# Attention and two feed-forward nets: weights of the later stages kept unsplit in device memory, and early work placed anew

### Which function is being tuned?

```python
# q, k, v: (8, 8, 576, 64); every block of 64 positions attends to itself
scores = scale * q_c @ k_c.T
attn = softmax(scores)                      # over the 64 keys of the block
x = heads_joined(attn @ v_c)                # (4608, 512)
# first net, 512 -> 1536 -> 512
xn = x / sqrt(mean(x * x) + 1e-6) * rms_g
x = (silu(xn @ w_gate) * (xn @ w_val)) @ w_out
# second net, 512 -> 2048 -> 512
h = x @ w_in2
out = (h * clip(h + 3, 0, 6) / 6) @ w_out2
```

### What was edited?

The units of the last three kinds are no longer split before they are stored: the seven sums go to device memory as they are, once, from the buffer in which they were made (`w_raw_b`), and `w_st` is gone. A load brings the unsplit block or slot into the LO half of its place in `wr`; ScalarE then copies it to the HI half and VectorE subtracts that from it in place, at the positions in `SPLIT_AT`. TensorE waits for that subtraction instead of the load. The 16 loads of q and k of a pair of steps are issued one per slot (two per slot for some) instead of all at once. GpSimd's third and fourth sum of x move by two slots, from 10 and 11 to 12 and 13, for all but the first of them. The order of the first steps on ScalarE and GpSimd is changed, with an early activation that loads the table of Exp, and the units 8 to 11 and the first halves of the down stages are placed anew.

```diff
-    wb_dram = nc.dram_tensor("wb_scratch", [P, NO, 2, KB, 256], F32).ap()
-    wc_dram = nc.dram_tensor("wc_scratch", [8, P, NO * 512], F32).ap()
-    wd_dram = nc.dram_tensor("wd_scratch", [P, NO, 2, KC, 256], F32).ap()
+    wb_dram = nc.dram_tensor("wb_scratch", [P, NO, KB, 256], F32).ap()
+    wc_dram = nc.dram_tensor("wc_scratch", [8, P, NO, 256], F32).ap()
+    wd_dram = nc.dram_tensor("wd_scratch", [P, NO, KC, 256], F32).ap()
...
+    def qk_slots(n2):
+        first, each = {5: (8, 2), 6: (20, 2), 7: (31, 2), 8: (39, 2)}.get(n2, (at_slot_of(2 * n2 - 4, SC) + 4, 1))
+        return [first + i // each if i < 14 else first + i - 14 if each == 1 else first + i // each for i in range(16)]
...
+    SPLIT_AT = {(0, 0): ((34, 8), (34, 9)), (0, 1): ((34, 10), (34, 11)), (0, 2): ((35, 9), (35, 10)),
+                (0, 3): ((36, 0), (36, 0)), (0, 4): ((36, 1), (36, 1)), (0, 5): ((36, 2), (36, 2)), (0, 6): ((36, 3), (36, 3)),
+                (1, 0): ((41, 3), (41, 3)), (1, 1): ((41, 4), (41, 4)),
+                (1, 2): ((42, 8), (42, 9)), (1, 3): ((42, 10), (42, 11)), (1, 4): ((43, 8), (43, 9)), (1, 5): ((43, 10), (43, 11)),
+                (1, 6): ((44, 8), (44, 9)), (1, 7): ((44, 10), (44, 11)),
+                (2, 0): ((63, 8), (63, 9)), (2, 1): ((64, 8), (64, 9)), (2, 2): ((66, 0), (66, 0)), (2, 3): ((66, 1), (66, 1)),
+                (2, 4): ((66, 2), (66, 2)), (2, 5): ((66, 3), (66, 3)), (2, 6): ((66, 4), (66, 4))}
...
 # sync queue
+        def stage(u):
+            sp.wait_ge(w_summed, 4 * u + 4)
...
+            sp.dma_start(dst, w_raw_b[:, u % 2]).then_inc(w_staged[u % 2], 16)
...
-                n = woven(m, slot, SC, 3)
-                if n is not None and n % 2 == 0 and n >= 8:
-                    for n2 in {8: (5,), 10: (6,), 12: (7, 8)}.get(n, (n // 2 + 2,)):
-                        if n2 < NN // 2:
-                            load_qk(n2)
+                for n2 in range(5, NN // 2):
+                    load_qk(n2, [i for i in range(16) if qk_slots(n2)[i] == 14 * m + slot])
...
 # TensorE
-                pe.wait_ge(block_loaded[o], 16 * (ph + 1))
+                pe.wait_ge(split_lo, split_no(2 * ph, o))
...
 # ScalarE
+        def splits(m, slot):
+            for ph, i in splits_at(m, slot, 0):
+                act.wait_ge((block_loaded, slot_loaded, block_loaded)[ph][i], (16, 16, 32)[ph])
+                place = split_place(ph, i)
+                act.activation(place[:, HI], place[:, LO].bitcast(F32), ACT.Copy).then_inc(split_hi, 1)
...
+        act.activation(row_sum[:, 0, 0:1], half[:, 0:1], ACT.Exp).then_inc(table_ready, 1)
...
 # VectorE
+        def splits(m, slot):
+            for ph, i in splits_at(m, slot, 1):
+                dve.wait_ge(split_hi, split_no(ph, i))
+                place = split_place(ph, i)
+                dve.tensor_tensor(place[:, LO], place[:, LO].bitcast(F32), place[:, HI].bitcast(F32), ALU.subtract).then_inc(split_lo, 1)
...
 # GpSimd
-                    first = 10 if f == 1 else 8
-                    if first <= slot < first + 4:
-                        x_sum(f, slot - first + 1)
+                    at_slot = {10: XT1, 11: XT2, 12: XT3, 13: XT4} if f == 1 else {8: XT1, 9: XT2, 12: XT3, 13: XT4}
+                    if slot in at_slot:
+                        x_sum(f, at_slot[slot])
...
-        for o in (4, 5, 6):
-            if o == 5:
-                for which in (1, 2, 4, 3):
-                    for st in range(2):
-                        operand_sum(D0 - 1, which, st)
-            pool.wait_ge(prod, prod_no(D0 - 1, 6, 1))
-            load_block(1, o)
+        for which in (1, 2, 4, 3):
+            for st in range(2):
+                operand_sum(D0 - 1, which, st)
+            if which < 3:
+                pool.wait_ge(prod, prod_no(D0 - 1, 6, 1))
+                load_block(1, 4 + which)
```

More of the change, by code:

```diff
@@ L212, in chunked_attention_then_two_ffns @@
     w_lo = sem("w_lo")
+    split_hi = sem("split_hi")
+    split_lo = sem("split_lo")
     w_staged = [sem("w_staged0"), sem("w_staged1")]
@@ L346, in blocks_of, with slot_of, block_of, split_no @@
         return w_raw_b[:, u % 2, PARTS[part]]
-    def parts_to(u, part):
[L349 to L354, removed]
+    def slot_of(i):
+        return wr[:, i * 3584:(i + 1) * 3584].rearrange("p (o l n) -> p o l n", o=NO, l=2)
+    def block_of(ph, o):
+        kn = (KB, KC)[ph]
+        return wr[:, o * 512 * kn:(o + 1) * 512 * kn].rearrange("p (l n) -> p l n", l=2)
+    def split_no(ph, i):
+        return (0, NO, NO + 8)[ph] + i + 1
+    def split_place(ph, i):
+        return slot_of(i).rearrange("p o l n -> p l o n") if ph == 1 else block_of(ph // 2, i)
+    def parts_to(u, part):
+        return slot_of(u % UA2)[:, PARTS[part]]
     def raw_loaded(u):
@@ L406, in chunked_attention_then_two_ffns @@
     for u in range(UB, U_B + 1):
-        m = 21 + 3 * ((u - UB) // 2) if u % 2 == 0 else 22 + 3 * ((u - UB - 1) // 2)
+        m = 20 + 3 * ((u - UB) // 2) if u % 2 == 0 else 21 + 3 * ((u - UB - 1) // 2)
         if u > UB + 1:
[L410 to L415, removed]
+            RAW_AT[u] = (m - 2, 13)
+        SUMS_AT[u] = (m, 9)
+        STAGE_AT[u] = (m, 13)
     def units_at(table, m, slot):
@@ L424, in in_b, with splits_at @@
     def in_b(g, after):
-        return [u for u in range(U_B, UEND) if 7 * (u - U_B) // 2 + after == g]
+        return [u for u in range(U_B + 1, UEND) if 7 * (u - U_B) // 2 + after == g]
+    SPLIT_AT = {(0, 0): ((34, 8), (34, 9)), (0, 1): ((34, 10), (34, 11)), (0, 2): ((35, 9), (35, 10)),
[6 rows of a table added]
+    def splits_at(m, slot, remainder):
+        return [where for where in SPLIT_AT if SPLIT_AT[where][remainder] == (m, slot)]
     block = nc.Block()
@@ L431, in _, with load_qk @@
     def _(sp):
-        def load_qk(n2):
+        def load_qk(n2, parts=range(16)):
             n = 2 * n2
@@ L436, in load_qk @@
             buf, which = (qk_a, qk_b, qk_c)[qk_buf(n)], qk_buf(n)
[L437 to L451, removed]
+            for part in parts:
+                if part == 0 and n2 == 7:
+                    sp.wait_ge(w_lo, part_no(UA2 - 1, 1))
+                elif part == 0 and n2 >= 2:
+                    sp.wait_ge(q_transposed, n if n2 in (5, 6) else n - 2)
+                    sp.wait_ge(k_transposed, n if n2 in (5, 6) else n - 2)
+                i, g, b = part // 8, part // 2 % 4, part % 2
+                e, hf = g // 2, g % 2
+                src, loaded = ((q, q_loaded[which]), (k, k_loaded[which]))[i]
+                by_parity = src[2 * p:2 * p + 4].rearrange("c (j e) (n t) d -> e n t (c j) d", e=2, t=TB)
+                sp.dma_start(buf[g * TB:(g + 1) * TB, i, :].rearrange("t (m b d) -> t b m d", b=CH // TB, d=TB)[:, b],
+                             by_parity[e, t * (CH // TB) + b][:, :, hf * TB:(hf + 1) * TB]).then_inc(loaded, 16)
         def load_v(n):
@@ L486, in load_raw @@
                 sp.wait_ge(attn_done, NN)
+            elif u < UB + 2:
+                sp.wait_ge(w_lo, part_no(u - 2, 1))
             else:
-                sp.wait_ge(w_lo, part_no(u - 2, 1))
+                sp.wait_ge(*staged(u - 2))
             if u < UB or UC <= u < UD:
@@ L497, in load_raw @@
                     sp.dma_start(by_half[:, :, i], src.rearrange("(k p) (h n) -> k p h n", p=P, h=2)[kt + i * kn]).then_inc(w_raw_loaded_b[u % 2], 16)
[L499 to L500 removed]
+        def stage(u):
+            sp.wait_ge(w_summed, 4 * u + 4)
             if u < UC:
[L502 removed]
+                dst = wb_dram[:, :, u - UB, :]
             elif u < UD:
[L504 removed]
+                dst = wc_dram[u - UC]
             else:
[L506 to L508 removed]
+                dst = wd_dram[:, :, u - UD, :]
+            sp.dma_start(dst, w_raw_b[:, u % 2]).then_inc(w_staged[u % 2], 16)
         def operands_of(m, st):
@@ L540, in weights_at @@
                 load_raw(u)
-            for u, part in parts_at(STAGE_AT, m, slot):
-                stage(u, part)
+            for u in units_at(STAGE_AT, m, slot):
+                stage(u)
         def load_half(ph, s, o, i):
@@ L630, in _ @@
                     store_c11_c22(m - 1, 1)
-                if m == B0 - 1 and slot in (8, 9):
-                    load_half(0, 0, 0, slot - 8)
+                if m == B0 - 2 and slot in (3, 4, 5):
+                    load_half(0, 0, (slot - 3) // 2, (slot - 3) % 2)
                 if slot == 11:
@@ L657, in _ @@
                     load_x(12)
[L658 to L662, removed]
+                for u in in_b(g, 1):
+                    stage(u)
+                for u in in_b(g, -3):
+                    if u > U_B + 1:
+                        load_raw(u)
         for m in range(C0, D0):
@@ L679, in _ @@
                     load_x(13 + s)
-                if m == D0 - 1 and slot in (4, 9):
-                    load_half(1, 0, 0, (4, 9).index(slot))
+                if m == D0 - 1 and slot in (4, 6):
+                    load_half(1, 0, 0, (4, 6).index(slot))
         for s in range(NSB):
```

(110 more changed lines are left out.)

36 lines of the change are left out of this document (14 added, 22 removed).

### Where does the old version spend its time?

The page is one execution under the profiler, slowest core; times in us unless marked ns, Lnnn a source line. Parts: engine busy times, 40 slices in busy tenths (PEclk is TensorE's granted clock), DMA queues, the critical chain, the costliest instruction groups (busy, mean ns, idle before and its releaser), DMA issues.

```text
span 1880.7 us, 30146 instructions
## 1 busy us (share of the span) xinstructions
PE 1699.7 (90%) x11367; PEld 1636.5 (87%) x11367; DVE 1016.6 (54%) x1393; ACT 911.4 (48%) x1466; POOL 743.5 (40%) x741
## 2 busy tenths in 40 slices
PE   7776988989899999889999889999999589999996
PEld 4665878888899999889999789999999489999996
DVE  3544665665776666455555365566664354454442
ACT  4564655655565554344444345545654144443441
POOL 4542233244777777321111036777776201110111
PEclk8787989989999999999999989999999789999998
DMA  8444656644446776998888976666659856656662
GB/s 151 106 115 108 150 144 150 148 110 138 141 157 233 237 243 217 358 336 315 302 309 303 365 299 242 218 244 219 214 182 345 329 210 217 213 195 207 204 203 82
DMA packets 359265, 407.27 MB, mean 217 GB/s; under 512 B 202448, under 2 KB 324304, under 8 KB 352976
## 3 DMA queue, kind: packets, MB, share of 16 engines
q1 hardware_dynamic: 347312, 351.86, 57.9%
q0 software_dynamic: 7584, 52.96, 7.7%
q10 hardware_dynamic: 4224, 0.52, 0.2%
HBM read 220.99 MB, written 184.29 MB: 215 GB/s over the span
## 4 chain that ended last, share of the span: by engine, by line
PE 56%; issue 11%; DMA 11%; POOL 6%; ACT 5%; DVE 5%; SPq 3%; POOLq 0%; ACTq 0%; DVEq 0%
PE bx L774 9%; PE by L774 9%; PE bx L775 9%; PE bx L776 9%; PE by L775 9%; PE by L776 9%; DMA hr_b<-h_scratch 8%; DVE hl_b L1345 2%; SPq L507 2%; ACT hl_b L1073 1%; DMA out_dram<-row 1%; POOL wr L1539 1%; DMA u_scratch<-ub 1%; DVE tx L1307 1%; SPq L497 1%
## 5 line engine op out<-in xcount | busy, mean ns | idle before, releaser
L774 PE MATMUL bx<-tx,wr 128*128 128x384 f32 x840 | 293.4, 349 | 11.3 <-DVE ub L1318 4.2
L774 PE MATMUL by<-tx,wr 128*128 128x384 f32 x840 | 291.2, 347 | 8.5 <-DVE vb L1318 4.6
L775 PE MATMUL bx<-tx,wr 128*128 128x384 f32 x840 | 286.0, 340 | 0.0
L776 PE MATMUL bx<-tx,wr 128*128 128x384 f32 x840 | 285.9, 340 | 0.0
L776 PE MATMUL by<-tx,wr 128*128 128x384 f32 x840 | 284.8, 339 | 0.0
L775 PE MATMUL by<-tx,wr 128*128 128x384 f32 x840 | 284.5, 339 | 0.0
L1345 DVE TENSOR_TENSOR hl_d<-hr_d,hl_d 128x1536 fp32r<-128x1536 f32 x84 | 147.3, 1787 | 143.2 <-ACT hl_d L1073 143.2
L1345 DVE TENSOR_TENSOR hl_b<-hr_b,hl_b 128x1152 fp32r<-128x1152 f32 x84 | 115.3, 1382 | 155.4 <-ACT hl_b L1073 154.8
L1073 ACT ACTIVATE hl_d<-hr_d 128x1536 fp32r<-128x1536 f32 x84 | 121.3, 1482 | 130.6 <-PE by L776 90.1
L774 PEld LDWEIGHTS bx<-tx,wr 128*128 128x128 f32 x840 | 161.5, 192 | 16.2 <-DVE ub L1318 4.6
L1620 POOL DMA_DIRECT2D out_dram<-row x72 | 38.0, 533 | 342.7 <-ACT row L1110 325.1
(11 more groups left out here) (154 smaller groups left out, 3920.8 us busy)
## 6 DMA issues: line engine op xcount, KB each, us to landing
hr_d<-u_scratch SPq DMA_DIRECT2D x84, 768.0 KB, 5.5
hr_b<-h_scratch SPq DMA_DIRECT2D x84, 576.0 KB, 7.1
u_scratch<-ut SPq DMA_DIRECT2D x48, 576.0 KB, 3.7
h_scratch<-ht SPq DMA_DIRECT2D x36, 576.0 KB, 4.2
u_scratch<-ub SPq DMA_DIRECT2D x96, 192.0 KB, 3.2
u_scratch<-ub SPq DMA_DIRECT2D x48, 384.0 KB, 2.9
wr<-wc_scratch POOLq DMA_DIRECT2D x8, 1792.0 KB, 13.9
wr<-wd_scratch POOLq DMA_DIRECT2D x7, 2048.0 KB, 10.4
```

The source lines that it names most:

```text
L774: pe.matmul(dst, w_hi, m_hi, start=start, stop=False, skip_group_check=not opens)
L775: pe.matmul(dst, w_hi, m_lo, start=False, stop=False, skip_group_check=not opens)
L776: return pe.matmul(dst, w_lo, m_hi, start=False, stop=stop, skip_group_check=not opens)
```

### How long did it take before?

| | |
|---|---|
| median of 3 runs | 1879.96 us (1879.61 to 1880.14) |
| the profiled execution | 1882.53 us, span 1880.7 us |
| mean granted TensorE clock | 0.951 |
| TensorE busy | 1699.7 us (90%) |
| VectorE, ScalarE, GpSimd busy | 1016.6, 911.4, 743.5 us |
| moved by DMA | 407.27 MB, 217 GB/s |
| high part of a half of 128x1536 on ScalarE (line 1073) | 1482 ns |
| low part of the same on VectorE (line 1345) | 1787 ns |
| load of a block `wr<-wd_scratch` | 2048 KB, median 10.4 us to landing |

### Faster or slower?

The kernel now needs 4.7% less time.

The kernel after takes 1792.72 us (median of 4 runs, 1791.21 to 1795.02) against 1880.05 us for the kernel before in the same comparison: 87.3 us less, a ratio of 0.9534 with a 95% interval of 0.9518 to 0.9551. The profiled execution took 1795.02 us, with a span of 1793.2 us and a mean granted TensorE clock of 0.972.

A forecast was written before the change was run, and what follows sets the result against it. TensorE was taken to set the time, busy 1699.7 of 1880.7 us, with its idle time and lost clock to be won. Gains of 31 + 46 less 15 made 62 us, so 1818 us, range 1790 to 1850.

The forecast's parts named there:

- 31 us in the attention stage: Attention stage and stalls up to 517 us: 15 us, some 12 us and 4 us to be won.
- 46 us at the places where stored weights come in: Two passes over stored weights, with half the bytes stored and loaded: 8, 6, 14 and 18 us to come back.
- 15 us given back for splitting on chip: Copy and subtraction between load and product, three or four blocks exposed at each of three turns: perhaps 15 us lost.
- the queue's traffic beside the burst: Attention stage: GpSimd's sums stand 15.65 us for a store of x in sync queue traffic beside q and k loads.
- The stall at step 3: Attention, 141 to 188 us, TensorE working 28.9 of 47 us: spread loads and later sums to win 15 us.
- the smaller ones: Smaller stalls of the same kind up to 517 us: some 12 us to be won.
- The new order of the first steps: First steps of the kernel: their new order to win 4 us.
- the rule that half of the lost time comes back: Stored weights: half of about 20, 14, 29 and 35 to 39 us lost, clock included, should come back.
- The weights' terms: Gains of 8 us from 752 to 846, 6 up to 1034, 14 up to 1175, 18 at the last turn.
- The strongest way to the slower side: Splits queue ahead of operand halves and evictions; 22 blocks cost 3.3 us each, ending about 1895 us; slower: 0.04.

### Why was the prediction right on the direction and 25 us short on the size?

The change made the kernel 87.3 us faster (1880.05 to 1792.72 us). The forecast was 1818 us with a range of 1790 to 1850: a gain of 62 us, made of 31 us in the attention stage, 46 us at the places where stored weights come in, and 15 us given back for splitting on chip. The time lies at the lower end of that range. Attention came out as forecast, in part by luck; the whole miss is in the weights, where 46 - 15 = 31 us were forecast and 57.1 came.

Stretches are told here by steps, timed from ScalarE's first copy out of the accumulators in each. A turn is the passage from one stage to the next, where stored weights are loaded: the first is at steps 34 to 36, the second at 41 to 44, the last around 66.

**The main cause is the halved traffic of stored weights.** With every weight store and load doubled again in the new kernel, it moved the old 407.27 MB and took 1846.63 us, 53.9 us more. The same bytes cut into twice as many DMAs took 1794.18 us, so it was the bytes and not the number of issues. With the stores alone doubled it took 1812.84 us, 20.1 us more: they hold up the hidden values that come back from device memory for the first down stage, for which ScalarE then waits 123.6 us in place of 90.4. The rest comes by difference from the loads at the turns, which were not doubled alone.

**The rival, the new placement, explains little.** With the traffic doubled and all else as in the new kernel, 52.9 of the 57.1 us were lost again. The 4.2 us left are the placement's gain less what the splits cost, 4 to 6 us, so the placement may be worth 8 to 10 us, an estimate by difference; the old placement with the halved traffic was not run. Nor was the longest hold-up of the old sync queue a matter of placement. It took 17.24 us to issue one weight store (from 1057.64 us), whose low part VectorE had finished at 1053.14 us, with the DMA engines at a share of 1.01, and the loads of hidden values behind it were issued only from 1074.93 us. In the new kernel no issue of that queue takes more than 2.5 us; with the traffic doubled one load of hidden values took 11.87 us to issue at the same turn.

**The second cause is the sync queue in the attention stage, with the order of GpSimd's sums.** With the q and k loads in bursts and the sums of x at their old slots, the new kernel took 1822.13 us, 29.4 us more. The two parts together give 83.3 of the 87.3 us. Of the attention part, bursts alone back cost 19.3 us. The mechanism is the time of issuing: 32 loads of 64 KB kept the queue for 18.3 us (150.28 to 168.61 us), and the store of x that GpSimd waited for stood behind them. That store took 5.4 us from issue to landing before and 5.1 after: it wasn't slowed by traffic. The forecast spoke of the queue's traffic beside the burst; it is the place in the queue. The moved sums act in the later groups: with them at their old slots too, steps 5, 8 and 11 took some 30.5 us in place of 25.5, since the inverse root that ScalarE waits for stood behind them in GpSimd's order (that wait was 57.0 us before, 16.7 after).

**Attention, forecast 31 us, came out at 30.5 by the step times.** The stall at step 3 was put at 15 us and gave 13.1; the smaller ones were put at 12 and steps 4 to 17 gave 18.3. The new order of the first steps was put at 4 us and gave nothing: the first up step started 6.6 us sooner, but steps 0 to 2 took 7.5 us longer. The good total is luck in part: errors that cancel.

**The largest miss is the rule that half of the lost time comes back.** The weights' terms were 8, 6, 14 and 18 us for the first turn, the first down stage, the second turn and the last turn, 46 in all, before the splits' price. Measured, with the splits' cost already in, they are 15.0, 11.2, 14.9 and 16.0 us. Without the splits of both down stages they would be 20.9, 13.0, 13.9 and 16.2, or 64 us (61 to 63 by the whole times of the kernels). The losses had been read as 20, 14, 29 and 35 to 39 us. So half was right at the second and the last turn, and the rule failed at the first turn and in the first down stage, where nearly all of it came back. In the down stage 190 us at a DMA share of 0.86 became 179 us at 0.82, with TensorE busy 176.42 of them: there nearly all of the loss was the traffic's, and doubling it again cost 17.0 us in that stage. At the last turn a wait of another kind stays. TensorE needs hidden values that the last up step has just made and that must be stored and loaded first; its longest wait there fell from 17.8 to 11.3 us, as their load took 5.9 us to land in place of 15.8, but the way through device memory is still there.

**The 15 us given back were sized some three times too high.** Without the splits of both down stages, a kernel that multiplies by what happens to lie in the high half, it took 1788.73 us, only 4.0 us less (6 by the ratios to the old kernel). The 15 us do not follow from their own prices either: nine to twelve blocks, three or four at each of three turns, at 3.3 us would be 30 to 40 us. The 14 splits are some 52 us of copies and subtractions, of which 4 to 6 lie in the path. The price of one was about right, 1.48 and 1.76 us for a block of the first net, and larger for the second, about 1.9 and 2.3. What was wrong is how often it lies in the path. A block's products take TensorE some 6 us in the first net (36 matmuls at about 0.17 us from one to the next), longer than a copy and a subtraction, and the engines can split one block while it multiplies the block before: VectorE was busy 59.50 of 102 us at the last turn and had the room. The cost shows where a block lands only as it is needed: at the first turn TensorE stood 4.67 us for the fifth block, and 1.22 us without the splits. For the second net's up stage the splits were not taken out, but steps 42 to 44, which hold six of its eight, took 47.4 us where they had taken 51.0.

The strongest way to the slower side was every split block costing its 3.3 us, 73 us for 22 blocks, and the whole ending at 1895 us. It set them against gains of about 58 us, where the sum's own gains are 31 + 46 = 77; with these it would have ended at 1876 us, no slower than the kernel before. What the 14 blocks of the down stages cost was 4 to 6 us.

**The clock followed the idle time.** TensorE's busy time fell by 20.6 us with the same instructions, from a mean clock of 0.951 to 0.972. Before the change the window from 1494 to 1511 us had 1.04 us of work and a granted clock of 0.54, near the lower level of 1.2 GHz, and the next, all busy, still had only 0.87 (length, busy time of TensorE, its weight loads, VectorE, ScalarE and GpSimd, then the clock, the DMA share and GB/s):

```profile
1511.00:1530.00 19.00, 19.00 (x98) 19.00 (x98) 8.44 (x7) 6.54 (x7) 0.00 (x0) 0.87 0.67 235
```

The Trainium skill, "TensorE: Matmul & The Clock Gate", "Part 1: The HAM clock gate", says that the throttled state is the default and that activity releases it; the trace agrees, with 0.54 in the idle window and 0.87 in the busy one behind it. A quarter of the gain (20.6 of 87.5 us) is this second part of the stalls.

### What carries over to other kernels?

Data that can be made again from half its bytes by engines with room is best kept in that form when transfers share the DMA engines with operands that are waited for: here 20 MB less stored and 20 MB less loaded were worth 54 us, and making it again cost 4 to 6. Price added work by asking whether it is shorter than what the bottleneck does meanwhile and whether its input lands in time, not by its own length. Look too at what is left when the traffic is gone: at the last turn it was a way through device memory that fewer bytes only shorten. In a queue that issues in order, a transfer that someone waits for must not stand behind a burst of small ones; count the issues ahead of it, here 32 in 18.3 us. And a stall is worth its idle time plus the clock that TensorE loses behind it.

### What did the runs show of the hardware that I had not expected?

- A q or k load of 64 KB keeps the sync queue for about 0.53 us (8 issues in 4.2 us), and 32 of them for 18.3 us. The size does not set it: the store of x, 768 KB, took 0.56 us, and a load of hidden values, 576 KB, 0.32 us (median).
- Twice as many DMAs for the same weight bytes changed the time by 1.5 us, while the same number of DMAs with twice the bytes cost 53.9 us.
- The issue of one DMA can itself take long when the DMA engines are full: 17.24 us for a weight store at a share of 1.01 in the kernel before, and 11.87 us for a load of hidden values with the traffic doubled (share 1.00 from 1025 to 1038 us), against at most 2.5 us in the kernel after. All that the same queue was to issue next stood behind it.
- Extra traffic costs time even where the mean DMA share stays below 0.9: in the first down stage the share was 0.86 with doubled traffic and 0.82 without, and the stretch took 196 and 179 us.
